# A new table of positions for a fused attention and two-expert kernel, with score copies on ScalarE and low parts on GpSimd

## The chip, the cores and the metric

The kernel runs on one core of one Trainium2 chip. The metric is the device time of one execution, in microseconds (us). The number to beat is the median of three executions.

## The reference: what is computed

A gated linear attention is followed by two feed-forward blocks. Cut to what matters:

```python
# q, k, v, f_logit: (4, 8, 768, 48); f = sigmoid(f_logit)
for t in range(S):
    state = f[:, :, t, :, None] * state + k[t] outer v[t]
    y[:, :, t] = q[t] @ state
x = y as (3072 tokens, 384)
h = x @ w_in                       # 384 -> 2048
g = h where h >= 1, 0 where h <= -1, else (h + 1) ** 2 / 4
x = g @ w_out                      # 2048 -> 384
a, b = x @ w1, x @ w2              # 384 -> 1024
out = ((a * b) @ w3) @ w_last      # 1024 -> 1024 -> 384
```

The last two products have no nonlinearity between them, so the kernel joins w3 and w_last into one matrix first.

## The kernel before, in words

**Numbers.** Every large product is made of three matmuls on split values: a value is its rounded part ("hi") plus the remainder ("lo"), and hi x hi, lo x hi and hi x lo are added in one bank (`in_parts`). ScalarE makes the hi part by a copy, VectorE the lo part by a subtraction.

**Units and rounds.** The 3072 tokens are six units of 512. After a prologue comes one round per unit: the first feed-forward block goes over 16 tiles of the 2048 inner columns. Tile i has an `up` of nine matmuls (x times w_in), then on ScalarE `ramp` (two activations: relu, square), on VectorE `gate` (a bound, written as `gated`), on ScalarE `high` (`g_hi`), on VectorE `low` (`g_lo`), then a `down` of nine matmuls (times w_out). After the last round comes the second block, which the change does not touch.

**What is laid between.** During round u the attention of unit u+1 runs (`main` steps) and the leaf work of unit u+2 (`leaf` steps). Leaf work makes scores and decays inside blocks of 16 tokens on VectorE: `gates` (sigmoid) and `k_copy` on ScalarE, `enter` (q_leaf), nine `product`, nine `sum` and three `scale` steps; GpSimd scales the keys. Attention takes that on TensorE: transposes of `k`, `q` and `tot`; three `level` steps of score products, each followed by masked copies of the scores on VectorE and by `q_next` and `k_next`; four `krow` transposes with a copy on ScalarE (`k_rows`); two `update` steps of the state; four `y` steps; four `x` transposes, whose hi and lo parts feed the next round. In the prologue the attention of unit 0, the leaf work of units 0 and 1 and the joining of w3 and w_last (`turn`: transposes of w3 rows; `join`: products) run together.

**What sets the order.** Nothing is scheduled at run time. Positions are numbered from -60 (`FIRST`); a round has 32 of them, two per tile. Each engine walks through all positions in order and issues what the tables place there: `MAIN_AT` and `LEAF_AT` (a list of positions for each step, for unit 0, unit 1 and the others), `JOIN_AT` and `PIECE_AT` (joining, and the split of w_in and w_out into hi and lo), `LAST_AT`. Up(i) stands at position 2i-3, down(i) at 2i+2; VectorE's gate(i) at 2i-1 and low(i) at 2i. Up(i+2) waits for gate(i), as they share a bank. An engine's queue is in order, so a step that waits holds up all that is behind it. At every position ScalarE takes `experts` (ramp or high), then `main`, then `leaf`, then `weights`. Two banks hold the wide results (level, update, y), three the short ones; the function `wait_bank` makes a step wait for whoever reads the bank's last contents.

**Buffers that matter.** k and q of a unit share one buffer (`kq_raw`): SyncE loads q only when ScalarE's `k_copy` is done, and `enter` needs q. The w3 rows have four slots; loads 4 to 7 (`load_w3`) stand in SyncE's queue between other loads and wait for the turn that frees the slot. The table of the order also says which products VectorE makes (`ON_VECTOR`): for unit 0 the first five of nine, for the others all.

## Time and profile before

| what | us |
|---|---|
| median of 3 executions (1019.37 to 1025.57) | 1024.08 |
| the profiled execution | 1023.75 |
| span from its first to its last instruction | 1022.0 |
| TensorE busy (8468 matmuls) | 909.8 |
| VectorE busy | 503.9 |
| ScalarE busy | 371.0 |
| GpSimd busy | 42.8 |

The mean granted clock of TensorE is 0.948 of full speed (2.4 GHz). In the rows PE is TensorE, PEld its weight loads, DVE is VectorE, ACT is ScalarE, POOL is GpSimd, SPq is the queue in which SyncE issues transfers. A busy share is an average over stages with different limits, so the span is read stage by stage: when a round starts, who waits in it, and for whom.

### The profile page before, as it was taken

How to read it: one execution, taken by the hardware profiler on the slowest of the kernel's cores; microseconds unless marked ns; L12 is line 12 of the kernel's file. 1: busy time of each engine (PE TensorE's matmuls, PEld its weight loads, DVE VectorE, ACT ScalarE, POOL GpSimd, SP SyncE). 2: the span in 40 equal slices, each digit the busy share in tenths (PEclk: the TensorE clock that was granted, in tenths of full speed). 3: DMA queues.
4: the chain of work that ended last, by engine and by line, in shares of the span. 5: the costliest groups of instructions: out<-in, count | busy, mean ns of one | idle time of the engine just before them, and what ended most of it. 6: DMA issues, size and time to landing. Idle time of an engine off the chain costs nothing.

```text
span 1022.0 us, 19784 instructions
## 1 busy us (share of the span) xinstructions
PE 909.8 (89%) x8468; PEld 766.5 (75%) x8468; DVE 503.9 (49%) x786; ACT 371.0 (36%) x687; POOL 42.8 (4%) x54
## 2 busy tenths in 40 slices
...
GB/s 219 131 65 209 26 173 98 1 14 106 47 15 20 96 48 18 16 101 43 22 14 41 34 1 1 140 107 31 63 1 63 3 59 9 54 15 17 22 10 31
DMA packets 75367, 55.78 MB, mean 55 GB/s; under 512 B 55056, under 2 KB 63760, under 8 KB 74768
## 3 DMA queue, kind: packets, MB, share of 16 engines
...
q8 instruction: 67, 1.10, 0.4%
...
## 4 chain that ended last, share of the span: by engine, by line
PE 48%; DVE 2%; issue 1%; ACT 1%; DVEq 0%; ACTq 0%
PE bank L1411 10%; PE bank L1409 10%; PE bank L1410 10%; PE bank L1153 6%; PE bank L1155 5%; PE bank L1154 5%; PE bank L1121 1%; PE bank L1087 1%; PE bank L1126 0%; ACT x_hi L742 0%; DVE gated L994 0%; DVE x_lo L988 0%; PE bank L1105 0%; PE bank L1093 0%; DVE state L972 0%
## 5 line engine op out<-in xcount | busy, mean ns | idle before, releaser
L1379 DVE TENSOR_TENSOR product<-bank,a_copy 128x512 f32<-128x512 f32 x48 | 33.2, 692 | 226.0 <-PE bank L1411 226.0
L773 ACT ACTIVATE g_hi<-gated 128x512 fp32r<-128x512 f32 x96 | 60.7, 632 | 203.4 <-DVE gated L994 203.4
L1153 PE MATMUL bank<-x_hi,w_in_hi 128*128 128x512 f32 x288 | 118.9, 413 | 9.4 <-DVE gated L994 7.2
L1153 PE MATMUL bank<-g_hi,w_out_hi 128*128 128x512 f32 x288 | 120.7, 419 | 1.7 <-DVE g_lo L999 1.7
L1154 PE MATMUL bank<-x_lo,w_in_hi 128*128 128x512 f32 x288 | 115.5, 401 | 0.0
L1155 PE MATMUL bank<-x_hi,w_in_lo 128*128 128x512 f32 x288 | 115.3, 400 | 0.0
L1154 PE MATMUL bank<-g_lo,w_out_hi 128*128 128x512 f32 x288 | 115.1, 400 | 0.0
L1155 PE MATMUL bank<-g_hi,w_out_lo 128*128 128x512 f32 x288 | 115.1, 400 | 0.0
L1409 PE MATMUL bank<-y_hi,w_hi 128*128 128x512 f32 x288 | 113.7, 395 | 0.0
L1410 PE MATMUL bank<-y_lo,w_hi 128*128 128x512 f32 x288 | 113.6, 395 | 0.0
L1411 PE MATMUL bank<-y_hi,w_lo 128*128 128x512 f32 x288 | 113.6, 394 | 0.0
L994 DVE SCALAR_TENSOR_TENSOR gated<-bank,gated 128x512 f32<-128x512 f32 x96 | 66.1, 688 | 66.6 <-ACT gated L765 66.0
L1333 ACT ACTIVATE a_copy<-bank 128x512 f32<-128x512 f32 x48 | 28.7, 599 | 190.3 <-PE bank L1411 190.3
L999 DVE TENSOR_TENSOR g_lo<-gated,g_hi 128x512 fp32r<-128x512 f32 x96 | 68.6, 714 | 39.6 <-ACT g_hi L773 39.6
L762 ACT ACTIVATE gated<-bank 128x512 f32<-128x512 f32 x96 | 56.7, 591 | 61.5 <-PE bank L1155 58.6
L1153 PEld LDWEIGHTS bank<-x_hi,w_in_hi 128*128 128x128 f32 x288 | 56.2, 195 | 22.3 <-DVE gated L994 8.1
L1153 PEld LDWEIGHTS bank<-g_hi,w_out_hi 128*128 128x128 f32 x288 | 55.8, 194 | 14.1 <-DVE g_lo L999 2.4
L1155 PEld LDWEIGHTS bank<-x_hi,w_in_lo 128*128 128x128 f32 x288 | 56.1, 195 | 12.4
L1155 PEld LDWEIGHTS bank<-g_hi,w_out_lo 128*128 128x128 f32 x288 | 55.6, 193 | 12.4
L1411 PE MATMUL bank<-w_joined_hi,product_lo 128*128 128x384 f32 x192 | 64.9, 338 | 0.0
L1410 PE MATMUL bank<-w_joined_lo,product_hi 128*128 128x384 f32 x192 | 64.9, 338 | 0.0
L1409 PE MATMUL bank<-w_joined_hi,product_hi 128*128 128x384 f32 x192 | 64.8, 337 | 0.0
(126 smaller groups left out, 1466.3 us busy)
## 6 DMA issues: line engine op xcount, KB each, us to landing
...
```

The costliest lines, as they stand in the source:

```text
L762: nc.scalar.activation(gt[:, i % GATED], h_bank[i % 2][:, 0:UNIT], ACT.Relu, bias=0.5, scale=0.5)\
L773: nc.scalar.activation(g[0][:, i % RING], gt[:, i % GATED], ACT.Copy).then_inc(sems["g_hi"], 1)
L994: nc.vector.scalar_tensor_tensor(gt[:, i % GATED], h_bank[i % 2][:, 0:UNIT], 1.0, gt[:, i % GATED], ALU.max, ALU.min).then_inc(sems["gated ...
L999: nc.vector.tensor_tensor(g[1][:, i % RING], gt[:, i % GATED], g[0][:, i % RING].bitcast(F32), ALU.subtract)\
L1153: nc.tensor.matmul(o, w[0], b[0], start=first, stop=False)
L1154: nc.tensor.matmul(o, w[0], b[1], start=False, stop=False)
L1155: return nc.tensor.matmul(o, w[1], b[0], start=False, stop=last_)
L1333: nc.scalar.activation(af[:, f % 2], a_bank[f % 2][:, 0:GROUP], ACT.Copy).then_inc(sems["a_copied"], 1)
L1379: nc.vector.tensor_tensor(pf[:, f % RING], b_bank[f % 2][:, 0:GROUP], af[:, f % 2], ALU.mult)\
L1409: nc.tensor.matmul(o, w[0], b[0], start=first, stop=False)
L1410: nc.tensor.matmul(o, w[0], b[1], start=False, stop=False)
L1411: return nc.tensor.matmul(o, w[1], b[0], start=False, stop=last_)
```

## The change

1. All tables of positions are new. In the leaf rounds the leaf work starts three positions later (`enter` at 14 instead of 11), `gates` and `k_copy` stay at 8; the four krow steps stand at 13, 14, 17 and 18 instead of 12, 12, 15 and 15; x at 29, 29, 29, 30 instead of 26 to 29. In the prologue the transposes of unit 0, the joining and the leaf work of unit 1 move, and level 1 of unit 1 stands at position 8 beside level 0.
2. The masked copies of levels 1 and 2 (four on VectorE in each unit) become plain copies of the rows concerned on ScalarE: four of 16 partitions with 512 elements and two of 32 partitions with 1,024. Masks are made for level 0 alone.
3. At odd positions ScalarE takes `main` ahead of `experts`.
4. The low part of every odd tile is made by GpSimd, in all six rounds.
5. Products: for unit 0 all on VectorE (those of the raw q and k moved behind the others, read from the loaded k); for unit 1 two on GpSimd, for the others one.
6. w3 rows 4 to 7 are loaded by ScalarE, right behind the copies that free their slot; the v rows of unit 0 are loaded ahead of k of unit 1.

The diff, cut to its core:

```diff
         MAIN_AT = {
-            None: (26, 27, 28, 29, -4, -4, -3, -3, -4, -2, -2, -1, -1, 2, 6, 9, 12, 12, 15, 15, 14, 19, 16, 18, 22, 24,
-                   2, 2, 6, 6, 9, 9),
...
+            None: (29, 29, 29, 30, -5, -4, -3, -3, -4, -2, -2, -1, -1, 3, 6, 9, 13, 14, 17, 18, 15, 20, 17, 18, 22, 24, 3, 3, 6, 6, 9, 9),
...
-        ON_VECTOR_FIRST, ON_VECTOR = (0, 1, 2, 3, 4), tuple(range(9))
-        LAST_AT = 13
...
+        ON_VECTOR = {None: (0, 1, 2, 3, 4, 5, 6, 8,), 0: (0, 1, 2, 3, 4, 5, 6, 7, 8,), 1: (0, 1, 2, 3, 4, 6, 7,)}
+        LAST_ON_VECTOR, GPSIMD_LOWS, GPSIMD_PIECES = (0, 1, 2, 3,), (1, 3, 5, 7, 9, 11, 13, 15), ()
+        LAST_AT = 15
...
+        def low_part(eng, on, i, u):
+            wait(eng, "g_hi", u, i + 1)
+            on.tensor_tensor(g[1][:, i % RING], gt[:, i % GATED], g[0][:, i % RING].bitcast(F32), ALU.subtract)\
+                .then_inc(g_lo[i not in GPSIMD_LOWS], 1)
...
             def load_w3(t):
-                if t >= 4:
-                    sp.wait_ge(turned, 2 * (t - 3))
-                sp.dma_start(w3s[:, t % 4], w3[t * P:(t + 1) * P, :]).then_inc(w3_in[t % 4], 16)
+                sp.dma_start(w3s[:, t], w3[t * P:(t + 1) * P, :]).then_inc(w3_in[t], 16)
...
-            for pos in range(FIRST, LAST):
+            for pos in range(FIRST, ROUND * UNITS):
+                if pos >= 0 and pos % ROUND % 2 == 0 and pos % ROUND // 2 in GPSIMD_LOWS:
+                    low_part(pool, nc.gpsimd, pos % ROUND // 2, pos // ROUND)
...
+                if kind == "level" and n:
+
+                    c = BLOCK[n]
+                    wait(act, "level_mm", u, n + 1)
+                    wait(act, "masked", u, 2 * n)
+                    rows = [r for r in range(P) if r % (2 * c) == 0]
+                    for r in rows:
+                        b = r % CHUNK // (2 * c)
+                        put = scores[r:r + c].rearrange("p m a (b h c) -> p b h a m c", h=2, c=c)[:, b, 1]
+                        got = wide[r:r + c, :, 0:M * HALF].rearrange("p a (m b c) -> p b a m c", b=HALF // c, c=c)[:, b]
+                        last = nc.scalar.activation(put, got, ACT.Copy)
+                    last.then_inc(sems["masked"], 2)
...
+                if t + 4 < T2:
+
+                    act.dma_start(w3s[:, t % 4], w3[(t + 4) * P:(t + 5) * P, :]).then_inc(w3_in[t % 4], 16)
...
-                if pos >= 0:
+
+                if pos >= 0 and pos % 2 == 0:
                     experts(pos // ROUND, pos % ROUND)
                 for step, u in main_at(pos):
                     main(step, u)
+                if pos >= 0 and pos % 2:
+                    experts(pos // ROUND, pos % ROUND)
```

ScalarE in a leaf round, from the high part of tile 7 on; `g_hi` is a high, the two `gated` are a ramp, `k_rows` the copy of a krow. Before:

```order
L773 ACTIVATE g_hi<-gated 128x512
L762 ACTIVATE gated<-bank 128x512
L765 ACTIVATE gated<-gated 128x512
L726 ACTIVATE k_rows<-bank 128x448 x2
L773 ACTIVATE g_hi<-gated 128x512
L762 ACTIVATE gated<-bank 128x512
L765 ACTIVATE gated<-gated 128x512
L773 ACTIVATE g_hi<-gated 128x512
L726 ACTIVATE k_rows<-bank 128x448 x2
L762 ACTIVATE gated<-bank 128x512
L765 ACTIVATE gated<-gated 128x512
L733 ACTIVATE y_rows<-bank 128x2x4x48
```

The same engine now, from the first krow copy on:

```order
L763 ACTIVATE k_rows<-bank 128x448
L810 ACTIVATE g_hi<-gated 128x512
L799 ACTIVATE gated<-bank 128x512
L802 ACTIVATE gated<-gated 128x512
L763 ACTIVATE k_rows<-bank 128x448
L810 ACTIVATE g_hi<-gated 128x512
L799 ACTIVATE gated<-bank 128x512
L802 ACTIVATE gated<-gated 128x512
L763 ACTIVATE k_rows<-bank 128x448
L770 ACTIVATE y_rows<-bank 128x2x4x48
L810 ACTIVATE g_hi<-gated 128x512
L799 ACTIVATE gated<-bank 128x512
```

The krow copies stood in two pairs, the second behind a `g_hi`; now each stands alone, and the third is ahead of its position's `g_hi`.

VectorE in the same round, from a low part ahead of level 2 to the start of the leaf work (`q_leaf` is `enter`; `q_cols`, `total_chunk` and `k_cols` are the step to the next level). Before:

```order
L999 TENSOR_TENSOR g_lo<-gated,g_hi 128x512
L994 SCALAR_TENSOR_TENSOR gated<-bank,gated 128x512
L952 COPY_PREDICATED scores<-masks,bank 128x16x32 x2
L926 TENSOR_TENSOR q_cols<-q_cols,total_71 112x32x32
L936 TENSOR_TENSOR total_chunk<-total_71 112x32
L937 TENSOR_TENSOR k_cols<-k_cols,total_71 112x32x32
L999 TENSOR_TENSOR g_lo<-gated,g_hi 128x512
L994 SCALAR_TENSOR_TENSOR gated<-bank,gated 128x512
L877 TENSOR_TENSOR q_leaf<-kq_raw,f_raw 128x16x2x48
L440 TENSOR_TENSOR products<-kq_raw,k_leaf 128x8x2x48 x2
L999 TENSOR_TENSOR g_lo<-gated,g_hi 128x512
L888 TENSOR_REDUCE leaf_scores<-products 128x2x8 x2
```

And now:

```order
L520 TENSOR_TENSOR g_lo<-gated,g_hi 128x512
L1035 SCALAR_TENSOR_TENSOR gated<-bank,gated 128x512
L969 TENSOR_TENSOR q_cols<-q_cols,total_71 112x32x32
L979 TENSOR_TENSOR total_chunk<-total_71 112x32
L980 TENSOR_TENSOR k_cols<-k_cols,total_71 112x32x32
L1035 SCALAR_TENSOR_TENSOR gated<-bank,gated 128x512
L520 TENSOR_TENSOR g_lo<-gated,g_hi 128x512
L1035 SCALAR_TENSOR_TENSOR gated<-bank,gated 128x512
L920 TENSOR_TENSOR q_leaf<-kq_raw,f_raw 128x16x2x48
L450 TENSOR_TENSOR products<-kq_raw,k_leaf 128x8x2x48 x2
L1035 SCALAR_TENSOR_TENSOR gated<-bank,gated 128x512
L1013 TENSOR_TENSOR state<-state,total_chunk 112x384
```

The masked copies are gone, `q_leaf` stands behind more gates than before, and every second `g_lo` is missing, as it is on GpSimd.

ScalarE in the prologue, from the high parts of w_last on (`w_turned_hi` belongs to the turns, `f_raw` is the sigmoid of unit 1, `k_leaf` its k_copy). Before:

```order
L798 ACTIVATE w_last_hi<-w_last_raw 128x768 x4
L716 ACTIVATE k_cols<-bank 112x16x4x4 x2
L748 ACTIVATE f_raw<-f_raw 128x1536
L805 ACTIVATE w_turned_hi<-bank 128x512 x2
L716 ACTIVATE q_cols<-bank 112x16x4x4 x8
L754 ACTIVATE k_leaf<-kq_raw 128x16x2x48
L809 ACTIVATE joined_rows_93<-bank 128x384
```

And now:

```order
L835 ACTIVATE w_last_hi<-w_last_raw 128x768 x4
L753 ACTIVATE k_cols<-bank 112x16x4x4 x2
L740 ACTIVATE total_69<-bank 112x16x8 x2
L842 ACTIVATE w_turned_hi<-bank 128x512 x2
L845 DMA w_rows<-in_moe_w_dram 128x1024
L753 ACTIVATE k_cols<-bank 112x16x4x4 x2
L753 ACTIVATE q_cols<-bank 112x16x4x4 x4
L842 ACTIVATE w_turned_hi<-bank 128x512 x2
L845 DMA w_rows<-in_moe_w_dram 128x1024
L753 ACTIVATE q_cols<-bank 112x16x4x4 x4
L849 ACTIVATE joined_rows_93<-bank 128x384
L785 ACTIVATE f_raw<-f_raw 128x1536
```

`f_raw` of unit 1 moved behind all q_cols of unit 0, and loads of w3 rows stand in ScalarE's queue.

## Rows read from the trace of the kernel before

**Rows 1.** Windows: length, busy PE, PEld, DVE, ACT, POOL, clock, DMA share, GB/s.

```profile
0.00:127.16 127.16, 89.82 (x1214) 84.20 (x1215) 85.27 (x126) 36.48 (x66) 18.53 (x34) 0.83 0.51 130
127.16:248.12 120.96, 96.06 (x1144) 76.81 (x1144) 76.25 (x118) 54.45 (x106) 6.06 (x5) 0.90 0.40 80
248.12:350.69 102.57, 89.61 (x1089) 72.38 (x1087) 64.22 (x103) 42.99 (x84) 6.07 (x5) 0.95 0.24 48
...
453.50:558.55 105.05, 92.21 (x1122) 74.33 (x1120) 65.02 (x104) 43.12 (x84) 6.07 (x5) 0.92 0.15 31
558.55:645.90 87.35, 82.32 (x1055) 66.37 (x1052) 41.43 (x74) 36.75 (x67) 0.00 (x0) 1.00 0.03 11
645.90:711.00 65.10, 65.10 (x287) 53.94 (x288) 31.37 (x43) 39.93 (x62) 0.00 (x0) 1.00 0.28 107
```

**Rows 2.** Timeline of TensorE at the end of round 2: start, duration, instruction.

```profile
452.71 1.03 PE L1069 MATMUL bank<-ident,q_leaf 128*112 128x128 f32 x8
```

**Rows 3.** Windows inside round 3, columns as in rows 1.

```profile
490.70:535.00 44.30, 36.07 (x503) 28.59 (x502) 37.52 (x61) 11.71 (x21) 6.07 (x5) 0.88 0.03 8
506.00:512.00 6.00, 5.68 (x45) 4.35 (x49) 1.65 (x4) 1.54 (x4) 2.26 (x2) 0.50 0.00 0
```

**Rows 4.** Waits of TensorE in round 3: total us, times, longest.

```profile
PE bank L1093 <- ACT k_rows L726: 9.4, 2, 8.0
PE bank L1069 <- DVE x_lo L988: 2.8, 3, 1.6
```

**Rows 5.** Timeline of ScalarE in round 3; in brackets the idle time before.

```profile
505.21 0.63 ACT L773 ACTIVATE g_hi<-gated 128x512 fp32r<-128x512 f32 x1 [6.20 <-DVE gated L994]
505.74 0.52 ACT L726 ACTIVATE k_rows<-bank 128x448 f32<-128x448 f32 x1
```

**Rows 6.** Timeline of VectorE in round 3.

```profile
490.77 1.76 DVE L877 TENSOR_TENSOR q_leaf<-kq_raw,f_raw 128x1536 f32<-128x1536 f32 x1 [3.92 <-issue]
...
499.03 1.56 DVE L999 TENSOR_TENSOR g_lo<-gated,g_hi 128x512 fp32r<-128x512 f32 x1
```

**Rows 7.** Timeline of SyncE's transfer queue in round 3.

```profile
483.30 3.76 SPq L516 DMA_DIRECT2D kq_raw<-in_q_dram  x8
```

**Rows 8.** VectorE's instructions by line and form: count, busy us, mean ns, idle before.

```profile
L999 DVE TENSOR_TENSOR g_lo<-gated,g_hi 128x512 fp32r<-128x512 f32 x96 | 68.6, 714 | 39.6 <-ACT g_hi L773 39.6
...
L952 DVE COPY_PREDICATED scores<-masks,bank 128x512 f32<-128x512 int32 x36 | 24.1, 721 | 23.5 <-PE bank L1087 23.5
...
L453 DVE TENSOR_TENSOR products<-q_leaf,k_leaf 128x768 f32<-128x768 f32 x20 | 18.2, 954 | 0.2
```

**Rows 9.** ScalarE's instructions by line and form.

```profile
L762 ACT ACTIVATE gated<-bank 128x512 f32<-128x512 f32 x96 | 56.7, 591 | 61.5 <-PE bank L1155 58.6 <-DVE g_lo L999 2.9
```

**Rows 10.** GpSimd's instructions by line and form.

```profile
L491 POOL TENSOR_TENSOR k_leaf<-k_leaf,f_raw 128x384 f32<-128x384 f32 x20 | 21.5, 1095 | 135.7 <-DVE products L453 104.4 <-DVE products L448 31.4
L483 POOL TENSOR_TENSOR k_leaf<-k_leaf,f_raw 128x768 f32<-128x768 f32 x5 | 9.1, 1820 | 325.8 <-DVE products L443 325.8
```

**Rows 11.** Timeline of GpSimd in round 3.

```profile
498.23 1.82 POOL L483 TENSOR_TENSOR k_leaf<-k_leaf,f_raw 128x768 f32<-128x768 f32 x1 [71.28 <-DVE products L443]
```

**Rows 12.** Waits of VectorE in the prologue.

```profile
DVE q_leaf L877 <- DMA first_q<-in_q_dram: 11.4, 1, 11.4
DVE w_turned_lo L1011 <- ACT w_turned_hi L805: 9.1, 3, 4.6
```

**Rows 13.** Timeline of ScalarE in the prologue.

```profile
44.21 1.48 ACT L748 ACTIVATE f_raw<-f_raw 128x1536 f32<-128x1536 f32 x1 [6.65 <-DMA f_raw<-in_f_logit_dram]
```

**Rows 14.** Waits of TensorE in the prologue.

```profile
PE bank L1166 <- DMA w_rows<-in_moe_w_dram: 8.0, 2, 4.1
PE bank L1069 <- ACT q_cols L716: 8.0, 1, 8.0
```

**Rows 15.** Waits of TensorE in round 0.

```profile
PE bank L1093 <- ACT k_rows L726: 11.4, 2, 8.2
PE bank L1153 <- DVE gated L994: 7.2, 1, 7.2
```

More of the change, by code:

```diff
@@ L127, in first_part @@
         ys = place("middle_out", [P, KD, UNIT], over="y_rows")
-        maskf = place("masks_float", [P, 2, LEVELS, HALF], over="k_rows")
+        maskf = place("masks_float", [P, 2, HALF], over="k_rows")
         first_q, first_k = (place(f"first_{n}", [P, ROWS], over="w_in_hi", skip=4 * ROWS * i) for i, n in enumerate("qk"))
@@ L188, in first_part @@
             y_mm=STEPS, y_ev=STEPS, y_add=4 * STEPS, x_tr=STEPS, x_hi=STEPS, x_lo=STEPS,
-            h_mm=T1, ramped=T1, squared=T1, gated=T1, g_hi=T1, g_lo=T1, g_mm=T1)
+            h_mm=T1, ramped=T1, squared=T1, gated=T1, g_hi=T1, g_mm=T1)
         sems = {n: ctx.enter_context(nc.semaphore(n)) for n in per_unit}
@@ L208, in first_part @@
         later_lo = ctx.enter_context(nc.semaphore("later_lo"))
+        g_lo = [ctx.enter_context(nc.semaphore(f"g_lo_{n}")) for n in ("gpsimd", "vector")]
         w_hi = ctx.enter_context(nc.semaphore("w_hi"))
@@ L220, in wait, with wait_g_lo @@
             eng.wait_ge(sems[name], unit * per_unit[name] + n)
+        def wait_g_lo(eng, unit, n):
+            vector = n - 1 not in GPSIMD_LOWS
+            mine = [i for i in range(T1) if (i not in GPSIMD_LOWS) == vector]
+            eng.wait_ge(g_lo[vector], unit * len(mine) + sum(i < n for i in mine))
         def later(unit):
@@ L399, in on_vector, with made_order @@
         def on_vector(u, n):
[L401 removed]
+            return n in ON_VECTOR.get(u, ON_VECTOR[None])
         def wait_made(eng, u, n):
+            done = made_order(u)[:made_order(u).index(n) + 1]
             for vector in range(2):
                 count = sum(on_vector(unit, m) == vector for unit in range(u) for m in range(PIECES))
[L407 removed]
+                count += sum(on_vector(u, m) == vector for m in done)
                 if count:
                     eng.wait_ge(made[vector], count)
+        def made_order(u):
+            return [*range(2, PIECES), 0, 1] if u == 0 else [*range(PIECES)]
         def last_piece(span):
@@ L601, in _ @@
                 sp.dma_start(wi_raw[:, kk], w_in[kk * P:(kk + 1) * P, :]).then_inc(w_landed[kk], 16)
-            for t in range(6, T2):
-                load_w3(t)
             for t in range(T2):
@@ L938, in main @@
                         .then_inc(sems["k_next"], 1)
-                elif kind == "level":
+                elif kind == "level" and n == 0:
                     c = BLOCK[n]
-                    if later(u) and n == 0:
+                    if later(u):
                         wait(dve, "scores_in", u + 1, per_unit["scores_in"])
+                    else:
+                        dve.wait_ge(mask_sum, 2)
                     wait(dve, "level_mm", u, n + 1)
-                    if n == 0 and u == 0:
-                        dve.wait_ge(mask_sum, 2)
-                    elif n:
-                        wait(dve, "masked", u, 2 * n)
-                    mask = masks[:, n].rearrange("p (b c) -> p b c", c=c).unsqueeze(1).to_broadcast([P, M, HALF // c, c])
+                    mask = masks[:].rearrange("p (b c) -> p b c", c=c).unsqueeze(1).to_broadcast([P, M, HALF // c, c])
                     for ab in range(2):
```

83 lines of the change are left out of this document (41 added, 42 removed), and 8 rows, old and new, of tables (LEAF_AT, MAIN_AT).

## The prediction

> **What bounds the kernel now.** The table of windows comes first: it cuts the span at the first up-matmul of each unit and shows TensorE's busy time, its granted clock and the other engines' busy time in each stage [rows 1]. From 645.90 to 711.00 TensorE has no idle time, at a clock of 1.00, for the 288 matmuls of one unit's first layers: 0.226 us a matmul, 2.03 us a position of nine. After 645.90 nothing is left to place, and those 376.1 us stay. What can move lies before: the prologue (127.16 us, TensorE busy 89.82, clock 0.83), round 0 (120.96), rounds 1 to 3 (102.57, 102.81 by the boundaries, 105.05) and round 4 (87.35).
>
> Round 4 is the yardstick. It has the attention of the last unit but no leaf work of a further one: TensorE is busy 82.32 us at clock 1.00 and idle 5.03. A leaf round adds only short groups on TensorE, the transposes of k, q and the totals; eight transposes begin at 452.71 [rows 2] and the next unit's up-matmul at 453.50, so 32 take 3.2 us and the totals 0.3. A leaf round at full clock needs 82.3 + 3.5 = 85.8 us. In round 3 TensorE was idle 12.84 and busy 92.21; 92.21 - 85.8 = 6.4 us went into running at 1.2 instead of 2.4 GHz. From 506 to 512 the granted clock is 0.50 [rows 3], after TensorE had stood still for 8 us.
>
> Next, who is waited for. In round 3 TensorE waits 9.4 us for k_rows on ScalarE, 8.0 of them at once, and 2.8 for x_lo on VectorE [rows 4]. ScalarE's timeline shows why k_rows is late: the copy begins at 505.74, right behind a g_hi that sat 6.20 us waiting for VectorE's gated [rows 5]. VectorE is the cause. At 490.77 it starts q_leaf after 3.92 us of idleness put down to nothing [rows 6]; by the code it waits for the q load, which SyncE issues only at 483.30 [rows 7], when ScalarE has copied k out of the shared buffer. And from there to 535.00 it has 37.52 us of work, while TensorE's 36.07 are 33 at full clock [rows 3]. 4.5 us too much plus 3.9 of idleness is 8.4, about the 9.4 that TensorE stands.
>
> **The leaf rounds.** Before, krow 2 and 3 stand at position 15 on ScalarE behind g_hi of tile 8, whose gate VectorE has behind all of position 14. Now they stand at 17 and 18, and at odd positions ScalarE does attention ahead of g_hi. So the copy at 17 needs no more of VectorE than position 15's gate, two positions (4.1 us) earlier. k_copy stays at position 8 and q_leaf goes from 11 to 14, 6 us later, more than the 3.92 it waited. I take the 8.0 away, and the 1.4 for krow 1, which no longer follows krow 0 in the same position.
>
> VectorE's load: leaf rounds have 65.02 us of it. Eight g_lo go to GpSimd (8 x 0.714), four masked copies to ScalarE (4 x 0.721), one product to GpSimd (0.954) [rows 8]: 9.55 us less, 55.5 a round. The busy stretch loses three of the g_lo and the product, 37.5 - 3.1 = 34.4 against 33 on TensorE, and the lead of two positions that a gate has over the up-matmul that needs it covers 1.4. What is late next is y 1: it follows y 0 by one position instead of two, and its bank needs VectorE's y_add. For that I put 2.5 us. At the turn of units x moves from 26-29 to 29-30: three x in a row use three banks, and only k 2 waits for the first x_lo; about 1 us remains of the 2.8.
>
> ScalarE gets six copies a unit. No row shows a copy of 16 or 32 partitions; a gated of 512 elements takes 0.591 [rows 9], so four of 512 and two of 1,024 are 8 x 0.59 = 4.7 us by elements. If ScalarE were the bound they would cost all of it, and at best less than nothing, since TensorE's next level no longer waits for VectorE's masked pair (1.44). ScalarE has 43 of 105 us busy and the copies run beside VectorE's next step of the level, two instructions of 1.2; I count zero.
>
> GpSimd's low of 512 elements is not in the trace; 384 elements take 1.10 and 768 take 1.82 [rows 10], so about 1.34. The path of an odd tile gets 0.6 us longer; four blocks of matmuls, 8 us, lie between a tile's up and its down, and the path needs some 3.3, so that hides. What doesn't hide is the port. At 499.03 a g_lo took 1.56 us instead of 0.71 [rows 6] while GpSimd scaled keys from 498.23 for 1.82 [rows 11]: 0.85 lost. Nine more GpSimd instructions a round cost VectorE from 0 (each meets a gate, a sum or idleness) to 9 x 0.85 = 7.7 us. I take 3, of which 1 reaches TensorE.
>
> The Trainium skill, page "SBUF — State Buffer", section "Who interferes with whom", calls this an exclusive lock held for a whole instruction, met by a VectorE instruction with two SBUF inputs and not by one with a single SBUF input. The trace agrees for that g_lo: it ends half a microsecond after GpSimd does. By that rule moving a g_lo can lose more than it saves, which is the first rival.
>
> So a leaf round is 85.8 busy + 4.5 idle (y 2.5, turn 1, port 1) + 1.2 at the low clock = 91.5 us; three are 274.5, against 310.4. Round 4 becomes 86.
>
> **Prologue and round 0.** VectorE carries the prologue: busy 85.27 of 127.16 us, and its chain starts only with the q load, after 11.4 us of waiting [rows 12], at about 17. Some 82 us of its work follow, so it idles 28 of the remaining 110. 9.1 of these are waits for w_turned_hi [rows 12]. One is ScalarE standing 6.65 us at f_raw of unit 1 [rows 13], queued ahead of the q_cols for which TensorE waits 8.0; another is a load of w_rows (two, 8.0 together) [rows 14]. Now f_raw of unit 1 goes from position 14 to 24, and ScalarE issues loads 4 to 7 itself as soon as the row buffer is read. VectorE's work becomes 82 - 2.9 (masked copies) + 3.8 (four products back from GpSimd) - 1.9 (two of unit 1 given to it) = 81. The q load of unit 1 is still late, a key scaling on GpSimd is waited for, and each level waits for the one before: I leave 17 of the 28 us idle. 17 + 81 + 17 = 115 us; 107 with 9 idle, 126 with 28. That ScalarE loads a second activation table ahead of f_raw costs nothing, as it falls before the q load lands.
>
> Round 0 loses two waits: 7.2 for the first gate [rows 15], since ScalarE stood at weight loads placed ahead of it (three pieces, now one), and the 11.4 for k_rows. It gains one: level 1 stands at the position of level 0, so TensorE waits for a masked pair and a step on VectorE, 1.4 + 2.7 = 4.1. With eight to eleven weight pieces still on VectorE I add 1 for new waits and take 2 off for the clock: 120.96 - 7.2 - 11.4 + 4.1 + 1 - 2 = 105, between 97 and 115.
>
> **The sum.** 115 + 105 + 274.5 + 86 + 376.1 = 956.6 us of span, against 1022.0. The profiled execution took 1023.75, so 1.75 lie around the span: 958.3; the median shown is 0.3 above it. Forecast 958 us, 6.4% faster, its own range 935 to 978.
>
> **The rivals.** Port takes it back: every GpSimd low meets a two-input operation, VectorE loses 0.85 where it saves 0.71, and keeps little more than the masked copies. Then 4 more us are idle in each leaf round and 3 more go to the low clock: rounds of 98.5, round 0 of 112, prologue 118, round 4 of 87. 118 + 112 + 295.5 + 87 + 376.1 + 1.75 = 990. For it: VectorE does many such operations in the busy stretch. Against it: sums and gates lie between them.
>
> Nothing gained: the waits move to y 1, the levels and the loads. With 125 for the prologue, 120 and 3 x 102 for the leaf rounds and 87, 1016, and up to 1024. For it: an 8 us stall is worth little where VectorE sets the pace. Against it: the 3.92 us of idleness and the order behind the stall are both gone.
>
> Slower: GpSimd's queue is in order, and the lows of tiles 9, 11 and 13 stand behind key scalings that wait for VectorE's products (one scaling waited 71.28 us [rows 11]). If VectorE comes to those products over 4 us after TensorE wants the down, TensorE stands there, and ScalarE's ramp two tiles on too. Three stands of 5 us a round with three spells at the low clock (3 us each) on 85.8 make 110; with 125 for round 0, 122 for the prologue and 89 for round 4, 122 + 125 + 330 + 89 + 376.1 + 1.75 = 1044. Against it: VectorE did those lows behind the same products before.
>
> **Chances.** Forecast 0.62, port 0.22, nothing gained 0.09, slower 0.07. A measurement of this kernel tells about 1% from no change. Faster by over 1% gets the first two and a little of the third: 0.85; within 1% 0.08; slower 0.07. The range, 930 to 1000, goes from a prologue of 107, round 0 of 97 and leaf rounds of 88 (932) to 10 above the port case.
>
> **What would show it.** Right: no wait for k_rows over 2 us in rounds 1 to 3; no idleness ahead of q_leaf there; those rounds at 88 to 95 us with a clock of 0.97 or more; the first up-matmul at 107 to 122; g_lo on GpSimd near 1.34. Wrong: TensorE waiting for g_lo of odd tiles, VectorE's q_cols or products stretched by half all through a round (port), or a new wait of over 5 us at y 1 or level 1.

## The result and the profile after

The changed kernel takes 954.1 us (median of 3, 952.7 to 955.24) against 1024.08: a ratio of 0.9326, 95% interval [0.9274, 0.9377]. The forecast was 958. The profiled execution took 955.24, its span is 953.5.

The windows by stage of the kernel after, cut at the first up-matmul of each unit, with the columns of [rows 1]:

```profile
0.00:121.34 121.34, 88.90 (x1214) 83.10 (x1215) 84.16 (x126) 41.72 (x73) 13.17 (x24) 0.86 0.55 144
121.34:232.87 111.53, 97.19 (x1143) 79.56 (x1143) 70.75 (x102) 59.52 (x114) 18.86 (x14) 0.90 0.37 70
232.87:320.27 87.40, 86.17 (x1086) 70.21 (x1087) 59.63 (x90) 47.00 (x88) 18.61 (x14) 1.00 0.25 48
320.27:407.66 87.39, 86.57 (x1121) 70.59 (x1120) 59.22 (x91) 47.55 (x90) 20.00 (x14) 1.00 0.27 52
407.66:495.05 87.39, 86.57 (x1122) 70.59 (x1119) 59.23 (x91) 47.56 (x90) 20.04 (x14) 1.00 0.28 48
495.05:577.18 82.13, 81.61 (x1055) 66.81 (x1053) 34.29 (x62) 41.47 (x73) 10.32 (x8) 1.00 0.07 18
577.18:953.50 376.32, 370.17 (x1738) 319.44 (x1736) 101.50 (x150) 114.23 (x200) 11.06 (x8) 1.00 0.14 42
```

Read them against the terms of the sum: prologue 121.34 for 115, round 0 111.53 for 105, the three leaf rounds 262.18 for 274.5, round 4 82.13 for 86, the rest 376.32 for 376.1. Five errors of +6.3, +6.5, -12.3, -3.9 and +0.2 make -3.1. That the total lies so near the forecast is luck: its parts are off by up to 12 us, both ways.

In the leaf rounds next to nothing is left to win from waits: TensorE is busy 86.57 of 87.39 us at clock 1.00. All waits of TensorE in round 3 after, where [rows 4] had 9.4 and 2.8:

```profile
PE bank L1103 <- DVE x_lo L1029: 0.4, 1, 0.4
```

ScalarE's timeline in round 3 after. The second krow copy (448.14) goes ahead of the g_hi that waits for VectorE. The third (455.01) is the copy of [rows 5], which stood behind a g_hi that waited 6.20 us; now it waits 1.17 us, and for TensorE:

```profile
448.14 0.53 ACT L763 ACTIVATE k_rows<-bank 128x448 f32<-128x448 f32 x1
449.57 0.63 ACT L810 ACTIVATE g_hi<-gated 128x512 fp32r<-128x512 f32 x1 [0.90 <-DVE gated L1035]
...
455.01 0.54 ACT L763 ACTIVATE k_rows<-bank 128x448 f32<-128x448 f32 x1 [1.17 <-PE bank L1127]
```

VectorE's timeline there: q_leaf has no idle time in brackets any more ([rows 6] had 3.92), while two products behind it take 2.92 us together.

```profile
444.35 1.75 DVE L920 TENSOR_TENSOR q_leaf<-kq_raw,f_raw 128x1536 f32<-128x1536 f32 x1
446.01 2.92 DVE L450 TENSOR_TENSOR products<-kq_raw,k_leaf 128x768 f32<-128x768 f32 x2
```

GpSimd's timeline at the same moment. Two such products took 1.82 us in the kernel before (at 492.45), and such a low 1.28 at 458.27, so here each held up the other:

```profile
446.02 2.10 POOL L520 TENSOR_TENSOR g_lo<-gated,g_hi 128x512 fp32r<-128x512 f32 x1 [5.21 <-ACT g_hi L810]
```

Single prices, from the groups by line and form of the kernel after (columns as in [rows 8]): a low part on GpSimd and on VectorE, and ScalarE's copies of the two upper score levels.

```profile
L520 POOL TENSOR_TENSOR g_lo<-gated,g_hi 128x512 fp32r<-128x512 f32 x48 | 67.1, 1397 | 370.3 <-ACT g_hi L810 370.3
L520 DVE TENSOR_TENSOR g_lo<-gated,g_hi 128x512 fp32r<-128x512 f32 x48 | 33.0, 688 | 24.2 <-ACT g_hi L810 24.2
L730 ACT ACTIVATE scores<-bank 16x512 f32<-16x512 f32 x24 | 14.1, 589 | 19.6 <-PE bank L1121 19.4
L730 ACT ACTIVATE scores<-bank 32x1024 f32<-32x1024 f32 x12 | 12.2, 1014 | 2.1 <-PE bank L1121 2.0
```

The estimates were 1.34 us for the first and 4.7 us a unit for the copies; measured are 1.40 and 4 x 0.589 + 2 x 1.014 = 4.4.

What is left lies ahead of round 1. Waits of TensorE in the prologue after, then in round 0 (total, times, longest):

```profile
PE bank L1103 <- DVE first_k_early L501: 8.4, 1, 8.4
PE bank L1121 <- DVE k_cols L980: 4.9, 1, 4.9
PE bank L1200 <- DMA w_rows<-in_moe_w_dram: 3.4, 1, 3.4
...
PE bank L1139 <- ACT k_rows L763: 4.9, 1, 4.9
PE bank L1121 <- DVE k_cols L980: 4.0, 1, 4.0
```

Gone are 8.0 for q_cols [rows 14], and 11.4 for k_rows (now 4.9) and 7.2 for gated [rows 15]; the 4.0 is the level 1 that the prediction priced at 4.1. VectorE's waits in the prologue after, which answer to [rows 12]:

```profile
DVE q_leaf L920 <- DMA first_q<-in_q_dram: 12.2, 1, 12.2
DVE w_turned_lo L1045 <- ACT w_turned_hi L842: 11.5, 4, 6.8
```

The second was to shrink and has grown from 9.1.

### The profile page after: what moved, and what is told of

Read it like the earlier page. It is cut to its first block, busy times and chain, and to the rows that moved or that the text cites. A ratio compares the mean times of both kernels' runs of the same rounds, so it can differ in the third digit from the quotient of the medians.

```text
span 953.5 us, 19770 instructions
## 1 busy us (share of the span) xinstructions
PE 897.2 (94%) x8468; PEld 760.3 (80%) x8468; DVE 468.8 (49%) x712; ACT 399.0 (42%) x724; POOL 112.1 (12%) x96
## 4 chain that ended last, share of the span: by engine, by line
PE 65%; DVE 11%; issue 3%; ACT 2%; DVEq 0%; ACTq 0%
PE bank L1445 11%; PE bank L1444 11%; PE bank L1443 11%; PE bank L1187 10%; PE bank L1189 9%; PE bank L1188 9%; DVE leaf_scores L931 3%; PE bank L1121 2%; DVE gated L1035 1%; PE bank L1103 1%; DVE y_rows L1024 1%; DVE state L1013 1%; DVE products L463 1%; PE bank L1139 1%; DVE q_leaf L501 1%
## 5 line engine op out<-in xcount | busy, mean ns | idle before, releaser
L1187 PE MATMUL bank<-g_hi,w_out_hi 128*128 128x512 f32 x288 | 118.1, 410 | 0.0
L520 POOL TENSOR_TENSOR g_lo<-gated,g_hi 128x512 fp32r<-128x512 f32 x48 | 67.1, 1397 | 370.3 <-ACT g_hi L810 370.3
L1445 PEld LDWEIGHTS bank<-y_hi,w_lo 128*128 128x128 f32 x288 | 54.2, 188 | 12.9
```

The source lines that it names most:

```text
L520: on.tensor_tensor(g[1][:, i % RING], gt[:, i % GATED], g[0][:, i % RING].bitcast(F32), ALU.subtract)\
L1187: nc.tensor.matmul(o, w[0], b[0], start=first, stop=False)
L1445: return nc.tensor.matmul(o, w[1], b[0], start=False, stop=last_)
```

## The experiments

Three questions stood open: whether the gain comes from the order of the leaf rounds, whether it comes from work taken off VectorE, and what it costs that VectorE and GpSimd hold each other up ("the port"). All medians are of 4 runs (10 for the offload alone), each beside runs of the kernel before (medians 1020.9 to 1023.5).

| run | us | ratio to before, interval | round 3 | round 0 | prologue |
|---|---|---|---|---|---|
| order alone, on the kernel before | 960.86 | 0.9400 [0.9349, 0.9451] | 87.69 | 110.69 | 124.97 |
| offload with the old leaf order | 1015.89 | 0.9921 [0.9893, 0.9949] | 102.73 | 119.54 | 122.57 |
| all lows on VectorE | 954.41 | 0.9342 [0.9285, 0.9398] | 87.53 | 111.28 | 118.88 |
| all lows on GpSimd | 958.05 | 0.9376 [0.9328, 0.9424] | 88.52 | 111.00 | 121.24 |
| leaf work enters at 11 | 978.42 | 0.9580 [0.9553, 0.9608] | 94.32 | 116.90 | 120.92 |
| experts first | 963.89 | 0.9428 [0.9404, 0.9453] | 89.28 | 114.41 | 121.50 |
| krow in pairs | 970.25 | 0.9496 [0.9467, 0.9524] | 91.45 | 111.48 | 122.41 |
| x at 26 to 29 | 960.57 | 0.9416 [0.9395, 0.9436] | 88.67 | 110.79 | 120.24 |
| level 1 at 11 | 948.66 | 0.9285 [0.9259, 0.9310] | 87.37 | 104.36 | 120.47 |
| level 1 at 11, masked copies on VectorE | 949.40 | 0.9310 [0.9286, 0.9333] | 87.40 | 104.87 | 121.56 |
| turns behind joins | 949.71 | 0.9309 [0.9289, 0.9329] | 87.36 | 113.22 | 114.44 |
| both | 943.28 | 0.9221 [0.9193, 0.9248] | 87.37 | 104.03 | 116.33 |

The three last columns are windows of one execution each. Round 3 repeats to 0.05 us (87.36 to 87.40) in the five kernels whose leaf order and lows are those of the kernel after. The prologue does not: in the nine kernels that have it as in the kernel after it took 118.88 to 122.57 us, and in the two that have it as before 124.97 and 127.16. A difference of 2 or 3 us there tells nothing.

**Order against offload.** The order alone, as an edit of the kernel before (the offload with the old order is the same edit taken back in the kernel after):

```diff
         MAIN_AT = {
-            None: (26, 27, 28, 29, -4, -4, -3, -3, -4, -2, -2, -1, -1, 2, 6, 9, 12, 12, 15, 15, 14, 19, 16, 18, 22, 24,
-                   2, 2, 6, 6, 9, 9),
+            None: (29, 29, 29, 30, -5, -4, -3, -3, -4, -2, -2, -1, -1, 3, 6, 9, 13, 14, 17, 18, 15, 20, 17, 18, 22, 24, 3, 3, 6, 6, 9, 9),
...
         LEAF_AT = {
-            None: (8, 8, 11, 11, 11, 13, 15, 15, 18, 18, 20, 20, 12, 12, 13, 16, 16, 19, 19, 21, 21, 14, 17, 22),
+            None: (8, 8, 14, 14, 14, 16, 18, 18, 21, 21, 23, 23, 15, 15, 16, 19, 19, 22, 22, 24, 24, 17, 20, 25),
...
-                if pos >= 0:
+                if pos >= 0 and pos % 2 == 0:
                     experts(pos // ROUND, pos % ROUND)
                 for step, u in main_at(pos):
                     main(step, u)
+                if pos >= 0 and pos % 2:
+                    experts(pos // ROUND, pos % ROUND)
```

> The kernel before with the new order of the leaf rounds and nothing else: the row of positions that units 2 to 5 use in both tables is the new one, and ScalarE does attention ahead of the experts at odd positions. The masked copies, all sixteen low parts and the ninth product stay on VectorE, and the prologue keeps its places. Theory 1 (the order removes the waits, as steps two and three of the prediction's leaf rounds say): TensorE no longer waits 8 us for k_rows nor VectorE for the q load, and rounds 1 to 3 fall from 103 to 88 to 93 us, so 1024 - 3 x 12 = about 985 us. Rival 2 (VectorE's load of 65 us a round sets the pace, and only taking work off it helps): only the 3.9 us of idleness go, rounds stay at 97 to 100 us with a new wait for VectorE of 4 us or more in the stretch behind q_leaf, and the time is about 1010 us.

> The changed kernel with the order of before in the leaf rounds: the row of positions that units 2 to 5 use in both tables is the old one, and ScalarE does the experts first at all positions. The copies on ScalarE, the low parts and the product on GpSimd and the new prologue stay. Theory 1 (order): the stall at k_rows and the idleness ahead of q_leaf come back, rounds 1 to 3 go from 87.4 to about 99 us, and the time is about 954 + 35 = 989 us. Rival 2 (load): with VectorE at 59 us a round the stall shrinks to 2 us or less, rounds stay at 88 to 92 us and the time at 956 to 968 us.

Measured: the order alone takes 960.86 us, the offload without it 1015.89. Both lie further out than theory 1 said (985 and 989). It counted rounds 1 to 3 alone, and these take 102.7 to 103.6 us under the old order, not 99; round 0 (110.69 with the order alone, 120.96 before) and round 4 (82.13 with the order alone, 87.35 with the offload alone) follow the order too. Windows of round 3, first of the order alone, then of the offload alone:

```profile
410.67:498.36 87.69, 86.44 (x1122) 70.58 (x1119) 64.16 (x104) 43.07 (x84) 6.12 (x5) 1.00 0.27 48
```

```profile
448.60:551.33 102.73, 90.39 (x1121) 73.11 (x1119) 59.56 (x91) 47.40 (x90) 19.44 (x14) 0.95 0.15 31
```

VectorE works 64.16 us in the fast one and 59.56 in the slow one, where TensorE still waits 8.0 us for k_rows:

```profile
PE bank L1126 <- ACT k_rows L764: 8.0, 2, 6.6
```

So the load theory falls for the leaf rounds. VectorE's gates point to the cause. A round has 16 tiles, so a gate is due each 87.4 / 16 = 5.5 us. Before, the gate ahead of q_leaf and the next three in round 3 came in three steps of 10.3, 8.0 and 11.8: 30.1 us.

```profile
486.17 0.68 DVE L994 SCALAR_TENSOR_TENSOR gated<-bank,gated 128x512 f32<-128x512 f32 x1
496.51 0.68 DVE L994 SCALAR_TENSOR_TENSOR gated<-bank,gated 128x512 f32<-128x512 f32 x1
504.49 0.68 DVE L994 SCALAR_TENSOR_TENSOR gated<-bank,gated 128x512 f32<-128x512 f32 x1
516.28 0.69 DVE L994 SCALAR_TENSOR_TENSOR gated<-bank,gated 128x512 f32<-128x512 f32 x1
```

The offload alone has them in 27.7:

```profile
481.55 0.69 DVE L1034 SCALAR_TENSOR_TENSOR gated<-bank,gated 128x512 f32<-128x512 f32 x1 [2.06 <-ACT gated L803]
490.73 0.68 DVE L1034 SCALAR_TENSOR_TENSOR gated<-bank,gated 128x512 f32<-128x512 f32 x1
498.18 0.68 DVE L1034 SCALAR_TENSOR_TENSOR gated<-bank,gated 128x512 f32<-128x512 f32 x1
509.27 0.69 DVE L1034 SCALAR_TENSOR_TENSOR gated<-bank,gated 128x512 f32<-128x512 f32 x1
```

The order alone, with more work on VectorE, has them in 20.5:

```profile
446.77 0.69 DVE L995 SCALAR_TENSOR_TENSOR gated<-bank,gated 128x512 f32<-128x512 f32 x1 [1.36 <-ACT gated L764]
453.01 0.68 DVE L995 SCALAR_TENSOR_TENSOR gated<-bank,gated 128x512 f32<-128x512 f32 x1
460.10 0.68 DVE L995 SCALAR_TENSOR_TENSOR gated<-bank,gated 128x512 f32<-128x512 f32 x1
467.31 0.69 DVE L995 SCALAR_TENSOR_TENSOR gated<-bank,gated 128x512 f32<-128x512 f32 x1
```

The round's time goes with the distance between these gates, and not with the sum of VectorE's work.

**The low parts and the port.** One line of the kernel after, two ways:

```diff
-        LAST_ON_VECTOR, GPSIMD_LOWS, GPSIMD_PIECES = (0, 1, 2, 3,), (1, 3, 5, 7, 9, 11, 13, 15), ()
+        LAST_ON_VECTOR, GPSIMD_LOWS, GPSIMD_PIECES = (0, 1, 2, 3,), (), ()
```

and with `tuple(range(16))` in place of the empty tuple.

> The changed kernel with all low parts on VectorE; nothing else differs. Per round VectorE gets 8 x 0.69 = 5.5 us more, and GpSimd's 8 x 1.40 = 11 us go. Theory (the low parts on GpSimd take load off the busy stretch and the port costs little): VectorE has 36 us or so against TensorE's 33 in the stretch behind q_leaf, rounds 1 to 3 take 89 to 92 us, and the time is 960 to 970 us. Rival (port takes back what the offload gives): products and q_leaf shorten from 1.15 to 1.41 us to 0.95, VectorE's busy time stays within 1 us of now, and the time is 950 to 956 us. If no engine but TensorE bounds the leaf rounds any more, the time is within 3 us of 954 as well, but VectorE's busy time is 4 us or more higher.

> The changed kernel with all sixteen low parts of a round on GpSimd, which doubles its instructions in the rounds. Each would meet a two-input operation of VectorE and cost it 0.85 us by the rival of the port, where it saves 0.69. Rival (port): VectorE's gates, products and q_leaf stretch, leaf rounds go from 87.4 to 91 us or more, and the time is 966 us or more. Theory (the lock falls mostly into time in which VectorE waits anyway): leaf rounds stay within 1 us of 87.4 and rounds 4 and 5 within 1 us of 82.1 and 65.1; the time is 950 to 958 us.

Windows of round 3, first with all lows on VectorE, then with all on GpSimd:

```profile
404.57:492.10 87.53, 86.43 (x1122) 70.60 (x1119) 61.38 (x99) 47.58 (x90) 7.99 (x6) 1.00 0.27 48
```

```profile
409.00:497.52 88.52, 86.54 (x1121) 70.56 (x1119) 56.86 (x83) 47.40 (x90) 30.09 (x22) 1.00 0.26 47
```

The times are 954.41 and 958.05 for 954.1: the first eight lows on GpSimd are worth nothing, the next eight lose 1.1 us a round, as TensorE then waits 1.5 for y_rows. VectorE is busy 61.38, 59.23 and 56.86 with 0, 8 and 16 of them there. Eight should save 8 x 0.69 = 5.5 us and save 2.15 and 2.4: 3.35 and 3.1 us go to the port. That is no even 0.4 us for each low. In round 3 of the kernel after, three of the eight lows meet a VectorE instruction with both inputs in SBUF (the memory in which all tiles but the banks lie) and stretch it: the products of 446.01 by 1.10 us, and these two, a step of q_leaf and leaf_total, by 0.82 and 1.10 (in the order alone, with no low on GpSimd, they take 0.96 and 0.35):

```profile
458.58 1.78 DVE L493 TENSOR_TENSOR q_leaf<-q_leaf,f_raw 128x768 f32<-128x768 f32 x1
483.96 1.46 DVE L953 TENSOR_TENSOR leaf_total<-f_raw 128x192 f32<-128x192 f32 x1
```

These three make 3.0 of the 3.35 us. A fourth low, at 472.27, was held up itself (2.15 us) and cost VectorE nothing; the other four met no such instruction. So the rival of the port had the price of a meeting about right (0.85). Wrong are its number of meetings, every low, and its way to TensorE. The expectations for all lows on VectorE fit in part: the time is within 3 us of 954, as the last sentence said, but VectorE's busy time is 2.15 us higher and not 4. With all on GpSimd, 958.05 is at the edge of the theory's 950 to 958.

The Trainium skill, page "SBUF — State Buffer", section "Who interferes with whom", says that a VectorE instruction with two SBUF inputs meets GpSimd's reads and one with a single SBUF input does not. The trace agrees: the products of 446.01 are stretched, while gates, with a bank as one input, take 688 ns on average with 8 lows on GpSimd, 688 with 16 and 689 with none.

**The parts of the order.** Each puts one part back into the kernel after:

```diff
-            None: (8, 8, 14, 14, 14, 16, 18, 18, 21, 21, 23, 23, 15, 15, 16, 19, 19, 22, 22, 24, 24, 17, 20, 25),
+            None: (8, 8, 11, 11, 11, 13, 15, 15, 18, 18, 20, 20, 12, 12, 13, 16, 16, 19, 19, 21, 21, 14, 17, 22),
```

> The changed kernel with the old row of leaf positions for units 2 to 5: the leaf work enters at position 11 instead of 14 and everything behind it three positions earlier. The attention row and ScalarE's order stay as changed. Theory 1a (what mattered is that the leaf work no longer stands in VectorE's queue ahead of the gates while it waits for q): the wait of q_leaf for the q load, 2.8 to 3.9 us a round, comes back, rounds 1 to 3 go from 87.4 to 95 us or more, and the time is 976 us or more. Theory 1b (what mattered is ScalarE's place for the krow copies, which the prediction named first): the gate two positions back covers the lateness, TensorE waits under 2 us a round for k_rows, and the time is 956 to 962 us.

```diff
-                if pos >= 0 and pos % 2 == 0:
+                if pos >= 0:
                     experts(pos // ROUND, pos % ROUND)
                 for step, u in main_at(pos):
                     main(step, u)
-                if pos >= 0 and pos % 2:
-                    experts(pos // ROUND, pos % ROUND)
```

> The changed kernel with ScalarE taking the experts ahead of attention at odd positions again, as before the change. Theory 1b (ScalarE's place for the krow copies): the copies at 13 and 17 stand behind a g_hi whose gate VectorE has behind the leaf work, TensorE waits 3 us or more for k_rows in each round, and the time is 965 to 985 us. Theory 1a (where the leaf work enters): with the leaf work at 14 that gate is not late, and the time stays within 954 to 960 us.

```diff
-            None: (29, 29, 29, 30, -5, -4, -3, -3, -4, -2, -2, -1, -1, 3, 6, 9, 13, 14, 17, 18, 15, 20, 17, 18, 22, 24, 3, 3, 6, 6, 9, 9),
+            None: (29, 29, 29, 30, -5, -4, -3, -3, -4, -2, -2, -1, -1, 3, 6, 9, 12, 12, 15, 15, 14, 19, 17, 18, 22, 24, 3, 3, 6, 6, 9, 9),
```

> The changed kernel with the old positions of the krow steps (12, 12, 15, 15) and of the state updates (14, 19) for units 2 to 5. The leaf row and ScalarE's order at odd positions stay as changed. Theory 1b (krow positions): the second pair, at 15, waits again, though ahead of its position's g_hi; TensorE waits 1.4 us for the pair in one position and 3 us or more for k_rows in each round, and the time is 965 us or more. Theory 1a (where the leaf work enters): it costs the 1.4 us of a pair in each round at most, and the time is 954 to 960 us.

```diff
-            None: (29, 29, 29, 30, -5, -4, -3, -3, -4, -2, -2, -1, -1, 3, 6, 9, 13, 14, 17, 18, 15, 20, 17, 18, 22, 24, 3, 3, 6, 6, 9, 9),
+            None: (26, 27, 28, 29, -5, -4, -3, -3, -4, -2, -2, -1, -1, 3, 6, 9, 13, 14, 17, 18, 15, 20, 17, 18, 22, 24, 3, 3, 6, 6, 9, 9),
```

> The changed kernel with the x steps of units 2 to 5 at positions 26, 27, 28 and 29 as before, instead of 29, 29, 29 and 30. Theory (the 5.2 us that round 4 lost, 87.35 to 82.13, and the same share of each leaf round come from where x stands at the turn of the units): TensorE waits about 2.8 us for x_lo again in rounds 1 to 4, these rounds get 2.5 to 5 us longer, and the time is 964 to 974 us. Rival (that share came from the krow positions, and the turn is worth the 1 us that the prediction took): rounds 1 to 4 get under 1.5 us longer, and the time is 955 to 960 us.

Round 3, 87.39 us after, gets 6.9 longer with the leaf work at 11, 4.1 with the krow pairs (and the state updates, which that run moves too), 1.9 with the experts first and 1.3 with the old x positions. That makes 14.2 of the 15.3 us between it and the run with all three edits back. The largest is where the leaf work enters. Waits of TensorE in round 3 with it at 11:

```profile
PE bank L1139 <- ACT k_rows L763: 2.5, 1, 2.5
PE bank L1155 <- DVE y_rows L1024: 2.2, 1, 2.2
PE bank L1187 <- DVE g_lo L520: 0.8, 1, 0.8
```

VectorE waits 2.6 us for the q load again; the gate behind it comes 9.0 us after the one ahead, for 5.1 after the change, and TensorE pays at three places and with 1.4 us of longer running (87.96 busy for 86.57). So theory 1a holds in time, though its rounds, 93.2 to 94.3 us, missed 95.

Expectations that failed: with the experts first, k_rows is waited for 0.3 us, not 3; the cost shows at y_rows (1.1) and x_lo (0.9), and 963.89 lies between what 1a and 1b said. The krow pairs reach 1b's time (970.25 for 965 or more), but with 2.0 us of waiting for k_rows and not over 3; 1.6 more are at y_rows. With the old x positions TensorE waits 2.0 us for x_lo, rounds 1 to 4 get 2.9, 1.3, 1.3 and 0.4 us longer, and 960.57 is close to the rival's 955 to 960. And x gives round 4 only 0.4 us, the krow positions 2.4, the experts' order 0.2: of the 5.2 us that round 4 gained, 2.2 are not given by any part alone and stay open (k 0, level 0 and y 0, each moved by one position, were not tried).

**Masked copies.** In the kernel with level 1 at 11, levels 1 and 2 go back to VectorE:

```diff
-        masks = place("masks", [P, HALF], I32)
+        masks = place("masks", [P, LEVELS, HALF], I32)
...
-                elif kind == "level" and n == 0:
+                elif kind == "level":
```

> The kernel of the run with level 1 of unit 1 at position 11 (948.7 us), with the masked copies of levels 1 and 2 on VectorE again, in all units, and masks for three levels; ScalarE's twelve instructions of 512 and 1,024 elements are gone. Theory (copies on ScalarE cost zero and gain nothing, since neither engine bounds the leaf rounds in this order): rounds 1 to 3 stay at 87 to 88 us, VectorE's busy time rises by 2.9 us a round, and the time is 946 to 952 us. Rival (the copies on ScalarE relieve the level steps, as they let VectorE go to the next step at once): each leaf round and round 0 get 1.4 us longer or more, and the time is 955 us or more.

949.40 us for 948.66; round 3 is 87.40 for 87.37, with VectorE at 62.74 for 59.22, 3.5 us more where 2.9 were expected. (ScalarE's copies are six a unit, 36 in all, and not twelve.) Copying on ScalarE costs nothing and gains nothing.

**Level 1, and the turns.** The kernel after, with level 1 of unit 1 and VectorE's steps behind it moved:

```diff
-            1: (28, 29, 30, 31, 4, 4, 4, 4, 1, 6, 6, 6, 6, 8, 8, 14, 17, 18, 20, 21, 18, 23, 21, 22, 25, 26, 8, 8, 11, 13, 14, 15),
+            1: (28, 29, 30, 31, 4, 4, 4, 4, 1, 6, 6, 6, 6, 8, 11, 14, 17, 18, 20, 21, 18, 23, 21, 22, 25, 26, 8, 8, 11, 11, 14, 14),
```

> The changed kernel with level 1 of unit 1, which stands at position 8 of round 0 together with level 0, at position 11, and the steps behind it on VectorE at 11 and 14. Theory (the wait of 4.0 us for k_cols in round 0 comes from the two levels in one position, as the prediction says): that wait goes, round 0 falls from 111.5 to 107 to 109 us and the time to 950 us. Rival (round 0 is set by VectorE's load, and every wait only moves): the wait goes but the one for k_rows, 4.9 us, grows by as much, round 0 stays at 111 to 113 us and the time within 953 to 957 us.

```diff
-        JOIN_AT = (10, 16, 18, 19, 22, 23, 20, 23, 23, 24, 24, 25, 29, 31, 32, 32, 28, 32, 33, 33, 34, 32, 36, 38, 39, 40, 36, 40, 42, 42, 43, 44, 44, 45, 45, 46, 46, 46, 47, 47)
+        JOIN_AT = (10, 16, 18, 19, 22, 23, 24, 23, 23, 24, 24, 25, 29, 31, 32, 32, 33, 32, 33, 33, 34, 35, 36, 38, 39, 40, 41, 40, 42, 42, 43, 44, 44, 45, 45, 46, 46, 46, 47, 47)
```

> The changed kernel with four turns of w3 rows later in the prologue. The rows have two slots, so the copies of turn t wait for join t-2; the new table has turns 2, 4, 5 and 6 at positions ahead of the last part of that join (20 against 23, 28 against 32, 32 against 34, 36 against 40), the table before had none so. Here they stand at 24, 33, 35 and 41. Theory (the prologue missed its 115 us because VectorE's queue stands at the low parts of these turns, 3.95 us at 45.68 and 6.81 us at 70.66, with the sums and the step of level 2 behind them): both waits go, the first up-matmul of unit 0 comes at 113 to 117 us instead of 121.3, and the time is 946 to 950 us. Rival (TensorE's own work or the w_in loads end the prologue, and VectorE's idle time is no part of the chain): the waits go and come back at y_rows, the prologue stays at 119 to 122 us, and the time within 952 to 956 us.

> The changed kernel with both mends: level 1 of unit 1 at position 11, and turns 2, 4, 5 and 6 behind the joins that free their slots. Theory (the two lose time in different places and add up): the prologue takes 114 to 115 us, round 0 104 to 106 us, and the time is 949.7 + 948.7 - 954.1 = 944 us or somewhat less (the stages alone give 940). Rival (the 7 us that round 0 lost with level 1 at 11 are the same 7 us that the prologue loses with the turns, as the weight pieces of VectorE fall behind in both): round 0 is back at 109 us or more, and the time 947 to 950 us.

The two slots are those of the turned rows: the copies of a turn fill one, and a join reads it. Where it started, in VectorE's timeline of the kernel after: it idles ahead of the low parts of turns 2 and 4, 10.8 us together, and at the second the step of level 2 is queued right behind it.

```profile
45.68 1.29 DVE L1045 TENSOR_TENSOR w_turned_lo<-bank,w_turned_hi 128x512 fp32r<-128x512 f32 x2 [3.95 <-ACT w_turned_hi L842]
...
70.66 1.29 DVE L1045 TENSOR_TENSOR w_turned_lo<-bank,w_turned_hi 128x512 fp32r<-128x512 f32 x2 [6.81 <-ACT w_turned_hi L842]
71.86 1.22 DVE L969 TENSOR_TENSOR q_cols<-q_cols,total 112x1024 f32<-112x1024 f32 x1
```

Prologue and round 0, with level 1 at 11:

```profile
0.00:120.47 120.47, 88.52 (x1215) 83.00 (x1215) 84.15 (x126) 41.56 (x73) 13.14 (x24) 0.85 0.53 145
120.47:224.83 104.36, 94.25 (x1143) 76.54 (x1144) 70.44 (x102) 59.26 (x114) 18.46 (x14) 0.94 0.38 76
```

With the turns behind the joins:

```profile
0.00:114.44 114.44, 82.10 (x1214) 77.26 (x1215) 84.91 (x126) 42.43 (x73) 13.16 (x24) 0.88 0.58 153
114.44:227.66 113.22, 98.52 (x1144) 80.58 (x1144) 70.73 (x102) 59.47 (x114) 18.85 (x14) 0.89 0.35 69
```

Both theories hold in the main: round 0 loses 7.2 us by one edit, the prologue 6.9 by the other, and with both the time is 943.28 us, below the changed kernel's 954.1. Not all of the prologue's 6.9 is sure. With the turns moved alone, round 0 took 113.22 us and the whole 949.71, 4.4 us less than 954.1; and the other kernel with that prologue took 116.33 us for it, where 114 to 115 were expected. Round 0 with level 1 at 11, 104.36 us, went below the 107 to 109 that were expected. In round 0 4.2 of the 7.2 are idle time of TensorE (14.34 to 10.11); the other 2.9 are running time (97.19 to 94.25), with the granted clock up from 0.90 to 0.94. The rival, that the wait for k_rows would grow by as much, is wrong: it stays at 5.0.

In the prologue TensorE's idle time stays at 32.4 and 32.3 us and its running time falls from 88.90 to 82.10, for the same matmuls. VectorE's wait for w_turned_hi falls from 11.5 to 0.8 us, but TensorE then waits 11.5 for w_turned_lo where it waited 3.0. What changed for TensorE is the clock. Both prologues have one low stretch early (from 18 and 16 us on) with 5 us of TensorE's work in it, and one that begins in their last 3 us. These are the others, first three of the kernel after, then the one with the turns moved:

```profile
55.60:65.70 10.10, 8.04 (x190) 7.57 (x194) 5.61 (x8) 3.84 (x5) 0.00 (x0) 0.50 0.09 29
83.00:86.20 3.20, 3.20 (x70) 2.78 (x70) 3.20 (x7) 0.00 (x0) 0.00 (x0) 0.50 1.02 425
93.20:99.80 6.60, 5.32 (x75) 5.26 (x76) 6.35 (x12) 0.49 (x1) 3.30 (x2) 0.50 0.02 6
71.10:81.10 10.00, 3.74 (x16) 3.77 (x17) 9.97 (x14) 1.74 (x3) 3.05 (x3) 0.50 0.90 311
```

TensorE is busy 16.56 us in the three and 3.74 in the one, and half of the difference, 6.4 us, is lost at 1.2 instead of 2.4 GHz. So between these two runs the turns cost slow running and not longer standing; the other kernel with the turns moved is busy 85.77 and idle 30.6 us in the prologue, 3.1 and 1.9 less than the kernel after. The two prologues with the old table, 124.97 and 127.16 us, lie above all nine with the new one, by 5.0 us in the mean. What its parts (f_raw, the w3 loads, the products) bring was not tried one by one. In round 0 the order alone, with the old row for unit 1, took 110.69 us for 111.53: the new places gain nothing there.

## Why the prediction was right, point by point

- **The stall at k_rows and the wait of q_leaf go.** Right, and shown by both directions: the order alone takes them away, and with the old order back TensorE waits 8.0 us for k_rows and VectorE 2.8 for q. But the prediction put the krow copies first and q_leaf second; by the runs entering at 14 is worth 6.9 us a round, the krow positions 4.1 and ScalarE's order 1.9.
- **VectorE's load.** Wrong as a cause. The step "4.5 us too much plus 3.9 of idleness is 8.4, about the 9.4 that TensorE stands" made the load half of the stall, and the offload half of the cure. With the load left on VectorE and the order new, the leaf rounds take 87.0 to 88.0 us; with 9.55 us moved away by count and the order old, 102.7 to 103.6. Load taken off VectorE was measured at 64.16 - 59.23 = 4.9 us a round, as the port took 3.35 of it back; the rest of the difference was not taken apart. So a round has 59.2 us of VectorE's work for the 55.5 that were forecast.
- **Leaf rounds, 91.5 against 87.4.** The mechanism was right and the idle term mis-sized: 4.5 us (y 1 2.5, turn 1, port 1) against 0.4 for x_lo and nothing for y 1 or the port in round 3. The 1.2 us at the low clock did not come either, as a round without stalls keeps clock 1.00; the 85.8 busy were 86.57. So the rounds came out just under the 88 to 95 named as the sign of being right.
- **Round 4, 86 against 82.13.** The prediction took about 1 us off, for the turn of the units; 5.2 came. By the runs 2.4 go with the krow positions, 0.4 with x and 0.2 with ScalarE's order; 2.2 stay open.
- **Port.** "I take 3", between 0 and 7.7: 3.35 measured for the eight lows, 3.0 of it in three meetings of 0.8 to 1.1 us, near the 0.85 of [rows 6]. "of which 1 reaches TensorE": none.
- **Copies on ScalarE at zero, GpSimd's low at 1.34.** Right: 0.7 us between the medians with and without the copies, and 1.40.
- **Prologue, 115 against 121.34.** Start 16.72 for 17 and 84.16 - 2.97 (two memsets and the masks, which lie ahead of its start) = 81.2 of work for 81; the idle term of VectorE failed, 23.4 us for 17. It said that the waits for w_turned_hi came from f_raw on ScalarE and from the w_rows loads. Both got better, f_raw waiting 0.28 and w_rows 3.4 us, and the wait grew, since turns 2 and 4 now stand ahead of the joins that free their slots. With the turns moved, the same three terms are 15.76 + 81.9 + 16.7 = 114.4. The order of the changed kernel was there to be read; the prediction read one wait's old cause and not the new neighbours. It also had no term for the clock in the prologue, where slow running is most of what the turns cost TensorE.
- **Round 0, 105 against 111.53.** Gate 7.2 gone, level 1 at 4.0 for 4.1: right. But the 11.4 for k_rows, taken off whole, left 4.9, and "2 off for the clock" did not come: running time is 97.19 us against 96.06 before. That one wait of 4.0 gives 7.2 when it is removed shows what was missing in the price of a wait: the slow running behind it.
- **Rivals.** Port: its price came true for three lows of eight, hidden from TensorE. Nothing gained: close to what the offload alone gives (1016). Slower: no wait of TensorE for a low of an odd tile stands in round 3.
